# The second layer's up projection as seven block products instead of eight

## The edit

The second layer's up projection is regrouped. Two 384-token blocks form a pair, and there are three pairs. For each pair and each part of 256 hidden columns, the product of a 2 x 2 block weight (two halves of the model columns, two chunks of hidden columns) with a 2 x 2 block of tokens is formed from seven block products by the Strassen-Winograd scheme. GpSimd forms four weight sums per step from the raw weights and their low parts; VectorE forms four token differences per pair, overwriting the block in place; ScalarE and VectorE split all seven token operands. VectorE combines the products (two intermediate sums, three outputs), then does ReLU and square. The down projection is as before, in 384-token blocks. Each part's weights are now read once per pair, 24 steps in all for 8 before, and ScalarE, VectorE and GpSimd code is written out for all steps. Operands of the first pair are made while the first layer runs, those of the next pairs in the steps before they are needed. Outputs are stored per pair.

```diff
+TB = 384
+PAIR = 2 * TB
+PAIRS = T // PAIR
+assert PAIRS * PAIR == T and C2 == 2 and KC == 4
+STEPS2 = PAIRS * PARTS2
+TILES2 = 2 * KC
+B11, B21, B22, T1, T3, T2, T4 = range(7)
+OPERANDS = 7
+SLOT = ({B11: 0, B21: 3, B22: 4, T1: 6, T3: 7, T2: 1, T4: 9},
+        {B11: 10, B21: 2, B22: 5, T1: 8, T3: 11, T2: 0, T4: 1},
+        {B11: 3, B21: 4, B22: 6, T1: 7, T3: 9, T2: 10, T4: 0})
+T_OPS = {T1: 1, T3: 2, T2: 3, T4: 4}
+A11, A12, A22, S1, S2, S3, S4 = range(7)
+PRODUCTS = 7
+P1, P6, P7, P5, P2, P4, P3 = range(1, 8)
+COMBINED = 5
...
+        def operand(pair, e):
+            m = PAIR * pair
+            k, t = {B11: (0, 0), T1: (0, 0), B21: (2, 0), T4: (2, 0), T3: (0, TB), B22: (2, TB), T2: (2, TB)}[e]
+            return acc[:, k:k + 2, m + t:m + t + TB]
+        def weight(w, parity, a, k):
+            first = {A11: k * P, A12: (2 + 2 * k) * P, A22: (3 + 2 * k) * P,
+                     S1: (6 + k) * P, S2: (8 + k) * P, S3: (10 + k) * P, S4: (12 + k) * P}[a]
+            return w[:, parity, first:first + P]
...
+            def low_in(m):
+                parity, raw0 = m % 2, raw_w[:, 0, :].rearrange("p (k c f) -> p k c f", k=2, c=2)
+                raw1 = raw_w[:, 1, :].rearrange("p (k c f) -> p k c f", k=2, c=2)
+                s1, s2, s3, s4 = (s_raw[:, i, :].rearrange("p (k f) -> p k f", k=2) for i in range(4))
+                pool.wait_ge(w_in[0], 16 * (sent2(0, m) + 1))
+                pool.wait_ge(w_in[1], 16 * (sent2(1, m) + 1))
+                if m:
+                    pool.wait_ge(s_split, m)
+                nc.gpsimd.tensor_tensor(s1, raw0[:, :, 1, :], raw1[:, :, 1, :], ALU.add).then_inc(s_done, 1)
+                nc.gpsimd.tensor_tensor(s3, raw0[:, :, 0, :], raw0[:, :, 1, :], ALU.subtract).then_inc(s_done, 1)
+                pool.wait_ge(s_done, 4 * m + 1)
+                nc.gpsimd.tensor_tensor(s2, s1, raw0[:, :, 0, :], ALU.subtract).then_inc(s_done, 1)
+                pool.wait_ge(s_done, 4 * m + 3)
+                nc.gpsimd.tensor_tensor(s4, raw1[:, :, 0, :], s2, ALU.subtract).then_inc(s_done, 1)
+                pool.wait_ge(w_hi_done[0], sent2(0, m) + 1)
+                hi = w2_hi[:, parity, 0:2 * P].rearrange("p (k f) -> p k f", k=2)
+                nc.gpsimd.tensor_tensor(w2_lo[:, parity, 0:2 * P].rearrange("p (k f) -> p k f", k=2), raw0[:, :, 0, :],
+                                        hi.bitcast(F32), ALU.subtract).then_inc(w_split[0], 1)
+                low_piece(1, sent2(1, m), w2_hi[:, parity, 2 * P:6 * P], w2_lo[:, parity, 2 * P:6 * P])
+                pool.wait_ge(s_hi_done, m + 1)
+                nc.gpsimd.tensor_tensor(w2_lo[:, parity, 6 * P:], s_raw[:, :, :].rearrange("p s f -> p (s f)"),
+                                        w2_hi[:, parity, 6 * P:].bitcast(F32), ALU.subtract).then_inc(s_split, 1)
+            def low_out(n):
+                for c in range(C2):
+                    low_piece(2 + c, sent2(2 + c, n), w2o_hi[:, n % 2, c, :], w2o_lo[:, n % 2, c, :])
...
+            def multiply(bank, parity, a, pair, e, first, last):
+                slot = SLOT[pair][e]
+                for k in range(2):
+                    mm = product(bank, weight(w2_hi, parity, a, k), weight(w2_lo, parity, a, k), 0,
+                                 (slots_hi[:, slot, k, :], slots_lo[:, slot, k, :]), TB, first and k == 0, last and k == 1)
+                mm.then_inc(product_done, 1)
+            def up(n, pair, parity):
+                a, b, c, d = up_ps
+                begins = isinstance(n, int) and n == PARTS2 * pair
+                warm = not isinstance(n, int) or n
+                for i in range(2):
+                    pe.wait_ge(w_split[i], sent2(i, n) + 1)
+                pe.wait_ge(s_split, n + 1)
+                if begins:
+                    pe.wait_ge(op_ready, OPERANDS * pair + OPERANDS - 2)
+                if warm:
+                    pe.wait_ge(relu11, n)
+                multiply(a, parity, A11, pair, B11, True, False)
+                if begins:
+                    pe.wait_ge(op_ready, OPERANDS * (pair + 1))
+                if warm:
+                    pe.wait_ge(combined, COMBINED * n)
+                multiply(b, parity, S2, pair, T2, True, True)
+                multiply(c, parity, S3, pair, T3, True, True)
+                multiply(d, parity, S1, pair, T1, True, False)
+                pe.wait_ge(p1_copied, n + 1)
+                multiply(a, parity, A12, pair, B21, False, True)
+                pe.wait_ge(combined, COMBINED * n + U2)
+                multiply(b, parity, A22, pair, T4, True, True)
+                pe.wait_ge(combined, COMBINED * n + C22)
+                multiply(d, parity, S4, pair, B22, False, True)
+            def down2(n, parity):
+                for i in range(2, PIECES2):
+                    pe.wait_ge(w_split[i], sent2(i, n) + 1)
+                pe.wait_ge(h2_ready, n + 1)
+                for j in range(2):
+                    for d in range(KC):
+                        pe.wait_ge(out_added, TILES1 + TILES2 * n + KC * j + d + 1)
+                        for c in range(C2):
+                            last = product(out_bank(d, LATE_BANKS), w2o_hi[:, parity, c, :], w2o_lo[:, parity, c, :], d * P,
+                                           (h2_hi[:, parity, 2 * j + c, :], h2_lo[:, parity, 2 * j + c, :]), TB,
+                                           c == 0, c == C2 - 1)
                         last.then_inc(out_done, 1)
...
+            pe.wait_ge(hid_done, CHUNKS1 + 1)
+            up(0, 0, 0)
             down(CHUNKS1 - 1, 1, 1, SENT1 - 1, range(KC), LATE_BANKS, LAST)
...
+            for pair in range(PAIRS):
+                n0 = PARTS2 * pair
+                if pair:
+                    up(n0, pair, 0)
+                    down2(n0 - 1, 1)
+                with pe.Fori(0, PARTS2 // 2 - 1) as two:
+                    for i in range(1, 3):
+                        up(n0 + 2 * two + i, pair, i % 2)
+                        down2(n0 + 2 * two + i - 1, (i - 1) % 2)
+                up(n0 + PARTS2 - 1, pair, 1)
+                down2(n0 + PARTS2 - 2, 0)
+            down2(STEPS2 - 1, 1)
...
+            def high_in(m):
+                parity = m % 2
+                raw0 = raw_w[:, 0, :].rearrange("p (k c f) -> p k c f", k=2, c=2)
+                if m >= 2:
+                    act.wait_ge(product_done, PRODUCTS * (m - 1))
+                act.wait_ge(w_in[0], 16 * (sent2(0, m) + 1))
+                nc.scalar.activation(w2_hi[:, parity, 0:2 * P].rearrange("p (k f) -> p k f", k=2), raw0[:, :, 0, :],
+                                     ACT.Copy).then_inc(w_hi_done[0], 1)
+                high_piece(1, sent2(1, m), w2_hi[:, parity, 2 * P:6 * P])
+            def high_sums(m):
+                act.wait_ge(s_done, 4 * (m + 1))
+                nc.scalar.activation(w2_hi[:, m % 2, 6 * P:], s_raw[:, :, :].rearrange("p s f -> p (s f)"),
+                                     ACT.Copy).then_inc(s_hi_done, 1)
+            def high_out(n):
+                if n:
+                    act.wait_ge(out_done, TILES1 + TILES2 * (n - 1))
+                for c in range(C2):
+                    high_piece(2 + c, sent2(2 + c, n), w2o_hi[:, n % 2, c, :])
+            def high_operand(pair, e):
+                if pair == 0 and e == 0:
+                    act.wait_ge(out_added, last_tiles(EARLY - 1))
+                if pair == 2 and e == 0:
+                    act.wait_ge(out_added, CREDIT + TILES1)
+                if pair and e == 0:
+                    act.wait_ge(product_done, max(1, PRODUCTS * PARTS2 * (pair - 1)))
+                if pair and e == T2:
+                    act.wait_ge(product_done, PRODUCTS * (PARTS2 * pair - 1) + P6)
+                if e in T_OPS:
+                    act.wait_ge(t_done, 4 * pair + T_OPS[e])
+                nc.scalar.activation(slots_hi[:, SLOT[pair][e], :, :], operand(pair, e),
+                                     ACT.Copy).then_inc(op_hi_done, 1)
...
+            early_operands = {0: (0,), 1: (2,), 2: (3,), 3: (4,)}
+            late_operands = {0: (1,), 7: (5, 6)}
+            for n in range(STEPS2):
+                pair, part = divmod(n, PARTS2)
+                if pair + 1 < PAIRS:
+                    for e in early_operands.get(part, ()):
+                        high_operand(pair + 1, e)
+                act.wait_ge(product_done, PRODUCTS * n + P1)
+                nc.scalar.activation(p1_sb[:, :], up_ps[0][:, 0:TB], ACT.Copy).then_inc(p1_copied, 1)
+                if pair + 1 < PAIRS:
+                    for e in late_operands.get(part, ()):
+                        high_operand(pair + 1, e)
+                if n + 1 < STEPS2:
+                    high_in(n + 1)
+                act.wait_ge(product_done, PRODUCTS * n + P2)
+                if n:
+                    act.wait_ge(h2_ready, n)
+                nc.scalar.activation(hid2[:, 0, :], up_ps[0][:, 0:TB], ACT.Relu).then_inc(relu11, 1)
+                if n + 1 < STEPS2:
+                    high_sums(n + 1)
```

(220 more changed lines are left out.)

30 lines of the change are left out of this document (6 added, 24 removed).

## The computation

```python
def reference(q, k, v, w_gate, w_val, w_out, rms_g, w2_in, w2_out):
    attn = attention(q, k, v)            # batch 4, 8 heads, 576 tokens, head size 64
    x = attn.transpose(0, 2, 1, 3).reshape(2304, 512)
    xn = x / sqrt(mean(x * x) + 1e-6) * rms_g
    g, val = xn @ w_gate, xn @ w_val     # 512 x 1536 each
    x = (silu(g) * val) @ w_out          # 1536 x 512
    h = np.maximum(x @ w2_in, 0.0)       # up projection, 512 x 2048
    return (h * h) @ w2_out              # down projection, 2048 x 512
```

## The kernel as it stood

| | before |
|---|---|
| time, median of 3 | 990.41 us (988.98 to 994.13) |
| profiled execution, its span | 991.2 us |
| TensorE matmuls busy | 965.8 us (97%), 4984 |
| VectorE busy | 568.2 us (57%) |
| ScalarE busy | 346.9 us (35%) |
| GpSimd busy | 297.0 us (30%) |
| read from HBM | 61.86 MB |

### Its profile

One profiled execution on the slowest core, in us unless ns is written; L12 is line 12 of the kernel. 1 busy time (PEld: TensorE's weight loads), 2 busy tenths in 40 slices (PEclk: granted clock), 3 DMA queues, 4 the chain that ended last, 5 costly groups with the idle time before them and its releaser, 6 DMA issues.

```text
span 991.2 us, 15325 instructions
## 1 busy us (share of the span) xinstructions
PE 965.8 (97%) x4984; PEld 808.3 (82%) x4984; DVE 568.2 (57%) x1040; ACT 346.9 (35%) x642; POOL 297.0 (30%) x222
## 2 busy tenths in 40 slices
PE   7989999999999999899999999999999999999998
PEld 5868878878888888688888888888888888888886
DVE  6865557756567555768555555545454545444444
ACT  4743344434345333344222342323222222323221
POOL 2544344634436555356333341010102020202000
PEclk9999999999999999999999999999999999999999
DMA  7613323242332223222222220010101010100013
GB/s 215 194 50 104 113 66 101 100 119 83 110 116 87 78 83 96 96 74 64 64 63 63 74 86 0 1 42 1 42 0 42 0 42 0 42 0 1 0 67 124
DMA packets 35641, 67.10 MB, mean 68 GB/s; under 512 B 3984, under 2 KB 4880, under 8 KB 35600
## 3 DMA queue, kind: packets, MB, share of 16 engines
q1 hardware_dynamic: 35168, 66.17, 21.4%
q10 hardware_dynamic: 432, 0.43, 0.2%
HBM read 61.86 MB, written 4.72 MB: 67 GB/s over the span
## 4 chain that ended last, share of the span: by engine, by line
PE 84%; DVE 4%; DMA 3%; issue 3%; POOL 2%; ACT 2%; SPq 1%; DVEq 0%; ACTq 0%; POOLq 0%
PE bank L541 75%; PE bank L456 3%; PE bank L480 3%; DMA raw_w<-weights 2%; POOL w_lo L336 2%; PE bank L468 1%; DVE acc L1010 1%; ACT w_hi L773 1%; PE bank L453 1%; PE bank L491 1%; DVE hid L990 1%; DVE acc L930 1%; DMA k_sb<-kT 1%; ACT h_hi L768 0%; PE bank L510 0%
## 5 line engine op out<-in xcount | busy, mean ns | idle before, releaser
L336 POOL TENSOR_TENSOR w_lo<-raw_w,w_hi 128x512 fp32r<-128x512 f32 x176 | 234.6, 1358 | 566.7 <-ACT w_hi L773 566.7
L541 PE MATMUL bank<-x_hi,w_hi 128*128 (+2 forms) x800 | 299.7, 375 | 1.6 <-POOL x_lo L364 1.6
L541 PE MATMUL bank<-x_hi,w_lo 128*128 (+2 forms) x800 | 295.9, 370 | 0.0
L541 PE MATMUL bank<-x_lo,w_hi 128*128 (+2 forms) x800 | 295.8, 370 | 0.0
L541 PE MATMUL bank<-h_hi,w_hi 128*128 128x512 f32 (+1 forms) x560 | 209.0, 373 | 7.0 <-DVE acc L1010 4.8
L541 PE MATMUL bank<-h_lo,w_hi 128*128 128x512 f32 (+1 forms) x560 | 207.9, 371 | 0.0
L541 PE MATMUL bank<-h_hi,w_lo 128*128 128x512 f32 (+1 forms) x560 | 207.8, 371 | 0.0
L1010 DVE TENSOR_TENSOR acc<-bank,acc 128x512 f32 (+2 forms) x360 | 207.4, 628 | 0.7 <-PE bank L541 0.7
L763 ACT ACTIVATE act_sb<-bank 128x512 f32<-128x512 f32 (+1 forms) x140 | 77.2, 551 | 289.7 <-PE bank L541 289.5
L541 PEld LDWEIGHTS bank<-x_hi,w_hi 128*128 128x128 f32 x800 | 150.8, 189 | 27.2 <-issue 1.8
L541 PEld LDWEIGHTS bank<-x_hi,w_lo 128*128 128x128 f32 x800 | 150.6, 188 | 27.2
(11 more groups left out here) (52 smaller groups left out, 546.0 us busy)
## 6 DMA issues: line engine op xcount, KB each, us to landing
raw_w<-weights SPq DMA_DIRECT2D x176, 256.0 KB, 2.9
q_sb<-qT SPq DMA_DIRECT2D x16, 288.0 KB, 3.2
k_sb<-kT SPq DMA_DIRECT2D x32, 144.0 KB, 3.9
out<-acc SPq DMA_DIRECT2D x4, 1024.0 KB, 4.5
v_sb<-v_local SPq DMA_DIRECT2D x8, 390.0 KB, 4.8
v_sb<-v_strided SPq DMA_DIRECT2D x8, 325.0 KB, 4.1
out<-acc SPq DMA_DIRECT2D x2, 256.0 KB, 3.1
mask_sb<-consts_bf ACTq DMA_DIRECT2D x1, 224.0 KB, 4.2
```

The source lines that it names most:

```text
L336: nc.gpsimd.tensor_tensor(lo, raw_w[:, i, :], hi.bitcast(F32), ALU.subtract).then_inc(w_split[i], 1)
L541: mm = nc.tensor.matmul(ps[:, 0:width], w[:, col:col + P], x, start=(first and p == 0), stop=(last and p == 2), skip_group_check=True)
```

## Measured

Slower: a run takes 1.6% more time than it did.

The changed kernel takes 1005.69 us (median of 4, 1004.75 to 1010.48) beside 990.07 us for the kernel before in the same measurement: a ratio of 1.0163, 95% interval 1.0137 to 1.0189. It is 1.6% slower, where 965.5 us was forecast.

The account below looks back on a forecast made before the run. TensorE was taken to bound the second layer: 2160 matmuls at 0.173 us, 375 us for 402, saving 25 to 27 us, less 1 to 3 us for final store and pair changes, gave 965.5 us, range 961 to 974.

Parts of the forecast that it names:

- The saving on TensorE: Second layer's matmuls: 402 us before, 375 us after; one product in eight of half the work, 25 to 27 us.
- the midpoint of the 256- and 512-token spacings: TensorE, second layer: 384-token matmuls start 0.173 us apart, between 0.113 and 0.233, with no weight-load floor down to 256 tokens.
- all fit: Second-layer step: added work on VectorE, GpSimd and ScalarE runs beside TensorE's 15.6 us; hidden block ready within 8.3 us down projection.
- GpSimd's 10.5 us: GpSimd per second-layer step: four weight sums, low parts of input and sums, two output pieces, 3840 columns, about 10.5 us.
- VectorE's 11 to 13 us: VectorE per second-layer step: combines, ReLU and squares, accumulations, low part; some 11 us, 13 with a next-pair operand.
- GpSimd's 1403 ns for 512 columns: The rate by which GpSimd's 3840 columns per second-layer step were priced at about 10.5 us.
- The pair changes: Changes of token pair in the second layer: with the larger final store, they may give back 1 to 3 us.
- The rival: Second layer: VectorE and GpSimd two thirds busy, TensorE waits over 1.5 us in each of 24 steps; 1.7 gives 1004; slower 0.05.
- the named chain of combine, square and split: Second-layer steps, slower case: this chain misses its deadline in all 24, so TensorE waits over 1.5 us each.

## Looking back

### Why the prediction was wrong

- **The saving on TensorE was sized right.** The forecast was 2160 matmuls of 384 tokens at the midpoint of the 256- and 512-token spacings, 375 us for 402. The spacing measured is 0.1733 us, which makes 374 us. One product more, in a version with the weight loads in another order in which TensorE's waits move along with the up projection, cost 24.2 us, against the 25 to 27 us that were to be saved. With the same load order and the part of GpSimd's work left out that lies beside VectorE's, a step takes 15.60 us and the kernel 969.21 us, inside the forecast range around 965.5. So the matmuls take what was forecast, once nothing makes them wait; the whole kernel, with all its work, was not run without waits.
- **The step that failed is "all fit".** GpSimd's 10.5 us and VectorE's 11 to 13 us were each set against TensorE's 15.6 us, as if they were independent. In a step of 17.38 us they were busy for 12.4 and 13.2 us, each still less than 15.6, and TensorE waited nevertheless. GpSimd's 1403 ns for 512 columns was taken from a kernel in which GpSimd was busy 11% of the time. In the changed kernel it is busy 69% and VectorE 73%, and where both work from SBUF alone the traces show one waiting for the other: a 512-column subtraction of GpSimd's takes 1.29 us by itself and 2.80 us behind VectorE's 1536-column one, and the 1152-column ReLU and square takes 1.36 or 2.47 us. VectorE's reads of PSUM banks are not touched (0.56 us beside a busy GpSimd). The Trainium skill, "SBUF — State Buffer", section "Who interferes with whom", says that an instruction of VectorE with two SBUF inputs and one of GpSimd that reads SBUF need the same interface, and that the second to start waits until the first has finished. The traces agree: with the new load order, a ReLU and square that began 1.26 us before the end of a GpSimd row finished 1.21 us after it, close to the 1.36 us that it takes undisturbed.
- **A ring was overlooked.** GpSimd's work was summed, but not the load between one step's work and the next. The input pieces of a step stood in the queue behind output pieces whose buffers GpSimd had not yet freed, and GpSimd idled about 5 us a step. With its lengthened rows that made a ring of some 17.4 us, and TensorE waited 1.2 us ahead of most up projections. With one queue in order, ScalarE also held the first block's ReLU behind its wait for the late load; after a change of pair, where the store of 1.5 MB went first as well, that made a wait of 3 us on TensorE. The pair changes were forecast at 1 to 3 us together with the final store; they cost 4.8 and 6.0 us, of which about 1.5 and 2.5 us are matmuls at a granted clock of 0.50 after the wait.
- **The main cause is the mutual blocking of VectorE and GpSimd.** Issuing the next step's input weights ahead of this step's output weights took the waits for GpSimd away and gained little or nothing (1005.07 us for 1005.69), because the blocked engine was then VectorE, whose ReLU and squares passed the deadline for freeing a bank by 1.0 us in most steps and by 3.0 us at the changes of pair. With the same instructions, only set going in another order by ScalarE, the time fell by 16 us to 988.62. With the overlapping GpSimd work left out and all of VectorE's there, it fell by 36 us to 969.21, and from 600 us on TensorE did not wait. In the changed kernel as it stands the blocking works through the ring: it lengthens GpSimd's rows. That ring was gone when the load was no longer late, and it opened when GpSimd did less: with the four weight sums left out, 4 us a step, and the load as late, TensorE no longer waited for GpSimd, but VectorE was late and the kernel took 998.92 us.
- **The rival had nearly the right total, in part by luck, and the wrong chance.** The way to a slower kernel was given as a chain that misses its deadline in each of 24 steps, 1.7 us each, 1004 us. It was given a chance of 0.05. The kernel took 1005.69, but TensorE waited for GpSimd's low parts of the weight sums, about 1.2 us in most steps, and the rest came from the changes of pair; the named chain of combine, square and split was the late one only with the load order changed or the weight sums left out. A warning stood in the kernel before: of 16 GpSimd rows of one form the median took 1294 ns and the longest 1740, and the mean of 1403 hid that.

It was not tried whether the original load order does without waits once the blocking is gone. By an estimate from rows it should: the sums and output pieces are about 2.5 us longer than undisturbed ones (1210, 1111 and 881 ns where 740 is usual, twice 2053 where 1292 is), and 17.4 less 2.5 is below 15.6. So it is not shown that the blocking alone makes the loss in the changed kernel, and the exact share of the late load stays open.

### What to carry to other kernels

When work moves from the bounding engine to VectorE and GpSimd, don't hold each one's busy time against the step: add up those instructions of both that touch SBUF only, and look at which of them will run at the same time and which one has a deadline. Put GpSimd's long instructions beside VectorE's reads of PSUM. And write the ring out for every buffer that is reloaded: the free, the place in the queue, the landing, the work.

### What was unexpected of the hardware

In both directions the blocked one was the engine that came second: GpSimd's output piece behind VectorE's low part, VectorE's ReLU behind GpSimd's row. So a local repair turned the victim round and left the time at 1005 us. TensorE's wait per step was nearly alike in both cases (1.21 us for GpSimd, 1.03 us for VectorE), by chance as far as the runs show. The effect is whole instructions, not a shared rate: two equal pieces in a row took 2.80 and 1.29 us. The spacing of matmuls at full granted clock, on the other hand, averaged over 12 to 90 of them, went evenly with the tokens: 0.113, 0.173 and 0.233 us for 256, 384 and 512 tokens, 0.060 us per 128 tokens, although a weight load is recorded with 0.19 us. And a wait of some 3 us cost more than itself: in the changed kernel the granted clock was 0.50 for 3.2 and 5.1 us after the two long ones, and 1.00 after those of 1.2 us.
